# Coefficients spread by a product, guards as ScalarE biases, and weight splits placed chunk by chunk, in an attention and gated-MLP kernel

### What is the reference?

```python
def attention(q, k, v, tau):          # 1 x 6016 x 256 each; normed over the 6016 rows
    qn = q / (norm(q, axis=1) + 1e-06)
    kn = k / (norm(k, axis=1) + 1e-06)
    s = kn.transpose(0, 2, 1) @ qn / tau        # 256 x 256
    s = s - s.max(-1, keepdims=True)
    a = exp(s)
    a /= a.sum(-1, keepdims=True) + 1e-09
    return v @ a

def moe(x, w_in, w_out, a, b):        # 256 -> 2048 -> 256
    h = x @ w_in
    P = a[0] + a[1]*h + a[2]*h**2 + a[3]*h**3
    Q = 1.0 + abs(b[0])*abs(h) + abs(b[1])*h**2
    return P / (Q + 1e-6) @ w_out

def moe2(x, w_gate, w_val, w_out):    # 256 -> 1536 -> 256
    return sigmoid(x @ w_gate) * (x @ w_val) @ w_out

out = moe2(moe(attention(q, k, v, tau)))
```

### Which lines change?

- The seven coefficients are loaded to one partition by the SP queue, where before ScalarE's queue loaded them to all 128; a product with a row of ones, ahead of the tenth chunk of k^T q, spreads them into PSUM, and VectorE makes the signed copies from there.
- The guards (1e-6, 1e-9) and 1/tau leave VectorE: ScalarE's Identity with a bias adds them. tau now scales the norm of k before the reciprocal, so VectorE loses three small operations and one of 128x256.
- ScalarE runs its warm-up Sqrt (which loads the function table) ahead of `split_v(0)`, does two weight chunks before the norms and not three, one after the Exp table and one after the first m tiles; the others move by one step (chunk 4 + `now`, before 5 + `now`).
- GpSimd waits for `v_lo` before its first subtraction, then does three chunks before block 0 and not two, so the last follows at `now` = 9 and not 10.
- In block 1, the wait for all 13 low parts is divided: ScalarE waits for 11, then at step 3 for all; TensorE waits for 10 at step 3 and for all at step 4.

```diff
@@ -69,7 +69,8 @@
     W1_CHUNKS = T1 // 4
-    W1_LO_FIRST, COEF_AFTER = 2, 7
+    EARLY_HI, EARLY_LO, COEF_AFTER = 4, 3, 7
+    COEF_SPREAD_BEFORE = 9
     NORMS_BEFORE = len(KQ_CHUNKS) - 1
@@ -152,10 +153,12 @@
         small = sb("small", [P, 16])
-        k_norm, k_inv, tau_inv = small[:, 0:2], small[:, 2:4], small[:, 4:5]
+        k_norm, k_inv = small[:, 0:2], small[:, 2:4]
+        neg_tau, neg_tau_guard = small[:, 4:5], small[:, 5:6]
         neg_min, row_sum, row_inv = small[:, 6:8], small[:, 8:10], small[:, 10:12]
-        consts = sb("consts", [P, 4])
+        consts = sb("consts", [P, 6])
         c_seed, c_square = consts[:, 0:1], consts[:, 1:2]
+        norm_guard, sum_guard = consts[:, 4:5], consts[:, 5:6]
...
@@ -292,6 +298,10 @@
                     sp.dma_start(q_in[n], q_v[:, t * C:(t + w) * C]).then_inc(kq_loaded[n], 16)
+                if n == COEF_AFTER:
+                    for c0, src, w0 in ((0, coef_a, 4), (4, coef_b, 2), (6, tau, 1)):
+                        sp.dma_start(coef[0:1, c0:c0 + w0],
+                                     src.rearrange("(o c) -> o c", o=1)).then_inc(coef_in, 16)
             load_v(0)
@@ -327,6 +337,8 @@
             nc.gpsimd.memset(consts[:, 3:4], 0.0).then_inc(g_lo_ready, PAIRS)
+            nc.gpsimd.memset(norm_guard, 1e-6)
+            nc.gpsimd.memset(sum_guard, 1e-9)
             nc.gpsimd.memset(ones[:], 1.0).then_inc(consts_ready, 1)
@@ -340,14 +352,15 @@
-            for n in range(W1_LO_FIRST):
+            pool.wait_ge(v_lo_ready, 1)
+            for n in range(EARLY_LO):
                 weights_lo(n)
                 for j, now, late, old, gone, early, second, left in slots(i, first, carry, head, tail):
-                    if isinstance(i, int) and i * PAIRS + j < len(chunks) - W1_LO_FIRST:
+                    if isinstance(i, int) and i * PAIRS + j < len(chunks) - EARLY_LO:
                         pool.wait_ge(h_read, now + 1)
-                        weights_lo(W1_LO_FIRST + now)
+                        weights_lo(EARLY_LO + now)
                     if old is not None and not unsplit(old):
@@ -391,29 +404,33 @@
                                      ACT.Square).then_inc(squared, 1)
-                if n == COEF_AFTER:
-                    for c0, src, w0 in ((0, coef_a, 4), (4, coef_b, 2), (6, tau, 1)):
-                        act.dma_start(coef[:, c0:c0 + w0], src.partition_broadcast(P)).then_inc(coef_in, 16)
-            split_v(0)
-            for n in range(W1_CHUNKS - 1):
-                weights_hi(n)
             act.wait_ge(consts_ready, 1)
             nc.scalar.activation(consts[:, 2:3], consts[:, 1:2], ACT.Sqrt, scale=-1.0)
+            split_v(0)
+            for n in range(2):
+                weights_hi(n)
             act.wait_ge(norms_summed, 1)
-            nc.scalar.activation(q_inv, ps_qnorm, ACT.Sqrt).then_inc(norms_rooted, 1)
-            nc.scalar.activation(k_norm, ps_knorm, ACT.Sqrt).then_inc(norms_rooted, 1)
-            weights_hi(W1_CHUNKS - 1)
+            nc.scalar.activation(q_inv, ps_qnorm, ACT.Sqrt).then_inc(norms_squared, 1)
+            nc.scalar.activation(k_norm, ps_knorm, ACT.Sqrt).then_inc(norms_squared, 1)
+            act.wait_ge(norms_squared, 1)
+            nc.scalar.activation(q_inv, q_inv, ACT.Identity, bias=norm_guard).then_inc(norms_rooted, 1)
+            act.wait_ge(norms_squared, 2)
+            act.wait_ge(coefs_ready, 1)
+            nc.scalar.activation(k_norm, k_norm, ACT.Identity, scale=neg_tau,
+                                 bias=neg_tau_guard).then_inc(norms_rooted, 1)
             nc.scalar.activation(consts[:, 3:4], consts[:, 1:2], ACT.Exp)
+            weights_hi(2)
             for c in range(CC):
                                      accum_out=row_sum[:, c:c + 1]).then_inc(exps_ready, 1)
+            act.wait_ge(exps_ready, CC)
+            nc.scalar.activation(row_sum, row_sum, ACT.Identity, bias=sum_guard).then_inc(sums_guarded, 1)
             nc.scalar.activation(consts[:, 2:3], consts[:, 1:2], ACT.Sigmoid)
                 split_m(n)
-            weights_hi(W1_CHUNKS)
-            act.wait_ge(coefs_ready, 1)
+            weights_hi(3)
@@ -456,11 +473,13 @@
                             act.wait_ge(y_added, PAIRS)
-                            act.wait_ge(w_lo_ready, len(chunks))
+                            act.wait_ge(w_lo_ready, len(chunks) - 2)
                         wait_count(act, y_added, old + (-1))
                         split_gated(*left)
+                    if is_block(i, 1) and j == 3:
+                        act.wait_ge(w_lo_ready, len(chunks))
                     if j > 0 and early is not None:
@@ -488,8 +507,8 @@
                         nc.scalar.activation(o_sb, acc_o, ACT.Copy).then_inc(o_ready, 1)
-                    if is_block(i, 0):
-                        weights_hi(W1_CHUNKS + j + 1)
+                    if isinstance(i, int) and i * PAIRS + j < len(chunks) - EARLY_HI:
+                        weights_hi(EARLY_HI + now)
@@ -517,12 +536,12 @@
             def constants():
-                dve.wait_ge(coef_in, 48)
-                link(nc.vector.tensor_scalar(neg_a[:], coef[:, 0:4], -1.0, None, ALU.mult))
-                link(nc.vector.tensor_scalar(abs_b[:], coef[:, 4:6], -1.0, None, ALU.mult))
-                nc.vector.tensor_tensor(abs_b[:], abs_b[:], coef[:, 4:6], ALU.max).then_inc(coefs_ready, 1)
-                link(nc.vector.reciprocal(tau_inv, coef[:, 6:7]))
-                link(nc.vector.tensor_scalar(tau_inv, tau_inv, -1.0, None, ALU.mult))
+                dve.wait_ge(coef_spread, 1)
+                nc.vector.tensor_scalar(neg_a[:], ps_coef[:, 0:4], -1.0, None, ALU.mult)
+                link(nc.vector.tensor_scalar(abs_b[:], ps_coef[:, 4:6], -1.0, None, ALU.mult))
+                nc.vector.tensor_tensor(abs_b[:], abs_b[:], ps_coef[:, 4:6], ALU.max)
+                link(nc.vector.tensor_scalar(neg_tau, ps_coef[:, 6:7], -1.0, None, ALU.mult))
+                nc.vector.tensor_scalar(neg_tau_guard, neg_tau, 1e-6, None, ALU.mult).then_inc(coefs_ready, 1)
@@ -532,7 +551,7 @@
                                             ALU.add).then_inc(summed, 1)
-                if n == COEF_AFTER + 2:
+                if n == COEF_SPREAD_BEFORE:
                     constants()
@@ -542,12 +561,9 @@
             dve.wait_ge(norms_rooted, 1)
-            link(nc.vector.tensor_scalar(q_inv, q_inv, 1e-6, None, ALU.add))
             link(nc.vector.reciprocal(q_inv, q_inv))
             dve.wait_ge(norms_rooted, 2)
-            link(nc.vector.tensor_scalar(k_norm, k_norm, 1e-6, None, ALU.add))
             link(nc.vector.reciprocal(k_inv, k_norm))
-            link(nc.vector.tensor_scalar(k_inv, k_inv, tau_inv, None, ALU.mult))
             dve.wait_ge(kq_multiplied, len(KQ_CHUNKS))
@@ -556,8 +572,7 @@
                 nc.vector.tensor_copy(att_t[:, :, c * P:(c + 1) * P], ps_attt[c]).then_inc(att_t_ready, 1)
-            dve.wait_ge(exps_ready, CC)
-            link(nc.vector.tensor_scalar(row_sum, row_sum, 1e-9, None, ALU.add))
+            dve.wait_ge(sums_guarded, 1)
             nc.vector.reciprocal(row_inv, row_sum).then_inc(row_inv_ready, 1)
@@ -680,6 +695,11 @@
             for n, (t, w) in enumerate(KQ_CHUNKS):
+                if n == COEF_SPREAD_BEFORE:
+                    pe.wait_ge(consts_ready, 1)
+                    pe.wait_ge(coef_in, 48)
+                    nc.tensor.matmul(ps_coef, ones[0:1, :], coef[0:1, 0:7], start=True,
+                                     stop=True).then_inc(coef_spread, 1)
                 if n == NORMS_BEFORE:
@@ -770,6 +790,8 @@
                     if is_block(i, 1) and j == 3:
+                        pe.wait_ge(w_lo_ready, len(chunks) - T2 // 4)
+                    if is_block(i, 1) and j == 4:
                         pe.wait_ge(w_lo_ready, len(chunks))
                         gate_and_value(*early)
```

More of the change, by code:

```diff
@@ L166, in attention_rational_gated_kernel @@
         ps_knorm, ps_qnorm = ps[:, 2, 0:CC], ps[:, 3, 0:C]
+        ps_coef = ps[:, 4, 0:7]
         M_BANKS = (2, 3, 6, 7)
         ps_attt = [ps[:, 6 + c, 0:C].rearrange("p (a b) -> p a b", a=CC) for c in range(CC)]
-        coef_in, ident0, ident_ready = sem("coef_in"), sem("ident0"), sem("ident_ready")
+        coef_in, coef_spread = sem("coef_in"), sem("coef_spread")
+        ident0, ident_ready = sem("ident0"), sem("ident_ready")
+        norms_squared, sums_guarded = sem("norms_squared"), sem("sums_guarded")
         consts_ready, coefs_ready = sem("consts_ready"), sem("coefs_ready")
```

### What does the profiler show before the change?

The page is one execution under the profiler, slowest core; times in us unless marked ns, Lnnn a source line. Parts: engine busy times, 40 slices in busy tenths (PEclk is TensorE's granted clock), DMA queues, the critical chain, the costliest instruction groups (busy, mean ns, idle before and its releaser), DMA issues.

```text
span 1229.8 us, 19453 instructions
## 1 busy us (share of the span) xinstructions
PE 1194.0 (97%) x6734; PEld 1165.9 (95%) x6734; DVE 1077.1 (88%) x1378; ACT 881.7 (72%) x1260; POOL 251.3 (20%) x144
## 2 busy tenths in 40 slices
PE   8888699999999999999999999999999999999998
PEld 7655699999999999999999999999999999999998
DVE  7689899999898999999899989989899999989842
ACT  6677676778686777778677777767677777768632
POOL 0133321212121212122122121212122121212110
PEclk9999999999999999999999999999999999999999
DMA  9902000000000000000000000000000000000000
GB/s 319 317 17 77 1 1 14 13 13 13 13 13 12 0 13 13 13 13 13 13 13 0 13 13 13 13 13 13 13 0 13 13 13 13 13 0 13 1 14 13
DMA packets 16148, 33.82 MB, mean 27 GB/s; under 512 B 1792, under 2 KB 6400, under 8 KB 16128
## 3 DMA queue, kind: packets, MB, share of 16 engines
q1 hardware_dynamic: 14832, 32.51, 7.7%
q10 hardware_dynamic: 1296, 1.05, 0.3%
HBM read 27.40 MB, written 6.16 MB: 27 GB/s over the span
## 4 chain that ended last, share of the span: by engine, by line
PE 91%; DVE 4%; ACT 2%; issue 1%; DMA 1%; POOL 0%; SPq 0%; ACTq 0%; DVEq 0%; POOLq 0%
PE ps L657 17%; PE ps L655 17%; PE ps L656 17%; PE ps L726 7%; PE ps L727 7%; PE ps L728 7%; PE ps L760 5%; PE ps L762 5%; PE ps L761 5%; PE ps L688 2%; DMA before<-in_moe_w_out 1%; ACT work L447 1%; DVE work L581 1%; DVE work L614 1%; DVE work L638 1%
## 5 line engine op out<-in xcount | busy, mean ns | idle before, releaser
L355 POOL TENSOR_TENSOR g_parts<-work,g_parts 128x752 fp32r<-128x752 f32 x120 | 218.7, 1822 | 819.3 <-ACT g_parts L461 819.3
L447 ACT ACTIVATE work<-ps,neg_a 128x752 f32<-128x752 f32 x128 | 125.4, 980 | 149.8 <-PE ps L657 87.9
L655 PE MATMUL ps<-v_hi,m_hi 128*128 128x376 f32 x512 | 173.2, 338 | 18.5 <-DVE m_lo L507 7.1
L657 PE MATMUL ps<-v_hi,m_lo 128*128 128x376 f32 x512 | 173.0, 338 | 0.0
L656 PE MATMUL ps<-v_lo,m_hi 128*128 128x376 f32 x512 | 171.8, 336 | 0.0
L726 PE MATMUL ps<-g_parts,w_hi 128*128 128x376 f32 x480 | 160.6, 334 | 0.0
L727 PE MATMUL ps<-g_parts,w_hi 128*128 128x376 f32 x480 | 160.0, 333 | 0.0
L728 PE MATMUL ps<-g_parts,w_lo 128*128 128x376 f32 x480 | 159.4, 332 | 0.0
L614 DVE TENSOR_TENSOR work<-work,ps 128x752 f32<-128x752 f32 x128 | 119.6, 935 | 43.9 <-ACT work L450 41.9
L483 ACT ACTIVATE work<-work,consts 128x752 f32<-128x752 int32 x128 | 117.6, 919 | 50.4 <-DVE work L638 50.4
L569 DVE TENSOR_TENSOR work<-work,ps 128x376 f32<-128x376 f32 x192 | 103.8, 541 | 52.7 <-PE ps L657 39.9
(11 more groups left out here) (100 smaller groups left out, 2839.1 us busy)
## 6 DMA issues: line engine op xcount, KB each, us to landing
work<-in_v SPq DMA_DIRECT2D x16, 376.0 KB, 3.0
out<-work SPq DMA_DIRECT2D x16, 376.0 KB, 2.3
kq<-in_k SPq DMA_DIRECT2D x9, 512.0 KB, 4.8
kq<-in_q SPq DMA_DIRECT2D x9, 512.0 KB, 5.9
before<-in_moe_w_out SPq DMA_DIRECT2D x5, 512.0 KB, 7.7
before<-in_moe_w_in SPq DMA_DIRECT2D x8, 256.0 KB, 7.6
before<-in_moe_w_gate SPq DMA_DIRECT2D x2, 512.0 KB, 10.0
before<-in_moe_w_val SPq DMA_DIRECT2D x2, 512.0 KB, 6.9
```

The source lines that it names most:

```text
L355: nc.gpsimd.tensor_tensor(g_lo[n], g[n], as_f32(g_hi[n]), ALU.subtract).then_inc(g_lo_ready, 1)
L447: nc.scalar.activation(poly[n], ps_h, ACT.Identity, scale=neg_a[:, 3:4], bias=neg_a[:, 2:3])
L655: nc.tensor.matmul(dst, l_hi, r_hi, start=(n == 0), stop=False)
L657: last = nc.tensor.matmul(dst, l_lo, r_hi, start=False, stop=(n == len(parts) - 1))
```

### How fast was the old version?

| what | value |
|---|---|
| time, median of 3 | 1231.52 us (1231.31 to 1232.96) |
| profiled execution | 1231.63 us, span 1229.8 us |
| TensorE busy, granted clock | 1194.0 us (97% of the span), 0.994 |
| VectorE, ScalarE, GpSimd busy | 1077.1, 881.7, 251.3 us |
| chain that ended last | TensorE 91%, VectorE 4%, ScalarE 2%, issue 1%, DMA 1% |

### What happened to the run time?

The edit saved 0.56% of the run time.

| | before | after |
|---|---|---|
| time, median of 6 | 1232.12 us (1231.31 to 1235.07) | 1225.91 us (1224.95 to 1227.08) |
| profiled execution, its span | 1231.63 us, 1229.8 us | 1227.08 us, 1225.3 us |
| mean granted clock of TensorE, profiled | 0.994 | 0.994 |

The ratio is 0.9944, 95% interval 0.9931 to 0.9957: faster by 0.56%, about 6.9 us (5.3 to 8.5). The profiled execution of after is the slowest of its six, so its span shows less than that, 4.5 us.

The account below looks back on a forecast made before the run. TensorE, busy without a gap from 150 us, sets the rate, so what is won in the first 150 us should reach the end nearly whole: 1231.5 - 2.2 - 2.6 = 1226.7 us, 8 times in 10 between 1224.3 and 1229.6.

Parts of the forecast that it names:

- Block 1: ScalarE's split of g in block 1: its 2.6 us wait for the last low part goes, saving 2.6 us.
- The scores: From the norms to the scaling of the scores: scaling starts 3.0 us earlier, less 0.8 us, so 2.2 us gained.
- The deduction: In the score chain: 0.8 us taken off the 3.0 us because GpSimd now subtracts beside VectorE throughout.
- The clock: TensorE's granted clock, 0.90 in the scores' stretch: may give a little back, counted as nothing.
- The coefficients: Loading of the coefficients: saves nothing visible, as TensorE fills that stretch.
- The risk named: Score chain's VectorE operations stretch beside GpSimd, costing about 2 us net; block 1's wait only replaced: about 1234 us; slower 0.03.

### Why was the prediction right, and where its terms were off?

The change was forecast to bring 4.8 us, to 1226.7 us; it measured 1225.91 us and a ratio of 0.9944, a gain of 5.3 to 8.5 us. So the time came within 0.8 us of the forecast, but the gain was larger than forecast, and the terms erred in both directions.

**The main cause** is that in the first 150 us, where chains of dependent operations and waits decide, the scores come earlier and one wait in block 1 goes; from 150 us TensorE is busy without a gap, and what is won by then reaches the end. In the traces the scaling of the scores starts at 52.33 us before and 48.97 after, and ScalarE's step 2 to step 3 of block 1 takes 10.50 and 7.78 us. The profiled executions add up so: after is 3.29 us ahead when block 0 begins, loses 1.25 up to step 2 of block 1 to the clock, wins 2.06 from step 2 to step 4, and holds 4.1 us from there on. That this is near the forecast's 4.8 is in part luck: the scores brought more than forecast, block 1 less, and the clock took some back.

**Block 1, forecast 2.6 us: right in mechanism, some 0.5 us too large.** ScalarE had waited 2.6 us for GpSimd's last weight subtraction, while TensorE waited 5.0; the forecast priced ScalarE's wait, rightly, as TensorE in the kernel after still waits 4.7 us there, for VectorE. Two measures were to end it: GpSimd makes a third weight part before block 0, and the wait for all 13 parts is divided. With both undone the wait of 2.59 us was back and the kernel took 1227.8 us at a ratio of 0.9965, by which the two are worth 2.6 us (1.9 by the medians). The traces of the kernels before and after settle it: step 2 to step 3 became 2.7 us shorter, but TensorE, without a gap by then, made ScalarE wait at step 4 and took 0.66 back, so step 2 to step 4 went from 17.72 to 15.66 us, a gain of 2.1 us. The forecast credited the two measures together. They are two remedies for one wait: with the divided waits alone undone step 2 to step 3 stayed at 7.78 us (ratio 0.9937), and with the third early chunk alone undone it lost 0.9 us that the next step gave back (ratio 0.9956, which by itself doesn't settle it; 15.89 us from step 2 to step 4 does).

**The scores, forecast 2.2 us: right in mechanism, too small.** The forecast took the scaling to start 3.0 us earlier and deducted 0.8 us for GpSimd's subtractions beside it. It started 3.36 us earlier: 3.08 us less from the norms' product to the scaling (6.74 before, 3.66 after), and the norms 0.28 us earlier in that execution. All of it was there when block 0 began. The deduction was the mis-sized term: it measured nothing. The reciprocal took 1.75 us and the scaling 0.48 us, with and without GpSimd beside them. The forecast had generalized from one operation, the subtraction for v, which took 3.10 us beside GpSimd and 0.93 in after, ahead of it. What gets held depends on the kind of operation. With the guards of the norms and 1/tau put back on VectorE, each TENSOR_SCALAR ended just behind the GpSimd subtraction that was running, the last after 2.06 us on 2 elements a partition, the reciprocals ran as always, and the kernel took 1231.08 us (ratio 0.9984). In the kernel before, q's guard had been held so too: it began at 48.96 us, GpSimd ended at 49.69, the guard at 49.84. So moving the guards was not only a matter of their own durations: VectorE lost just the operations that GpSimd, with a third subtraction in that very stretch, would have held. This fits the Trainium skill's page "SBUF — State Buffer", section "Who interferes with whom": by it, a VectorE operation with two inputs in SBUF (against a GpSimd one that reads SBUF), or one such as tensor_scalar in its two-port mode, is blocked until GpSimd's instruction is done if that one was first, and one with at most one SBUF input outside that mode is not. The traces agree in the times, though they don't show the mode: 3.10 us for the one with two SBUF inputs, 0.93, 0.41 and 2.06 us for TENSOR_SCALAR, and an unchanged 0.48 us for the scaling, with one input in PSUM.

**Of the two parts of the scores, each is needed.** ScalarE's order (table load and a third weight split out of the way) is 2.03 us between the norms and the scaling; with it undone the kernel took 1230.34 us (ratio 0.9970). With the guards back on VectorE the scaling started 2.63 us later. The two overlap with one another and with the end of k^T q at 48.57 us, so they don't add.

**The clock, counted as nothing: it was worth some 2 us by the medians.** Before, TensorE idled 5.19 us ahead of the transposes and the clock was down for the first tiles of m; after, it idles 2.11 us, and in three of five traces with that gap the clock stayed at full and the way from the scaling to the first polynomial took 8.1 us and not 9.3 to 9.6. In the profiled execution of after the clock fell there too, and again just ahead of step 1 of block 1. So its span shows 4.5 us where the medians show 6.2. The executions on record bear this out: at an equal mean granted clock of 0.994 after took 1226.39 and 1227.08 us and before 1230.0 to 1230.95, some 4 us more; but half of the six of after had 0.996 or more (1224.95 to 1225.43 us), and 24 of 28 of before had 0.993 or less. The 2 us is an estimate, the 6.2 us less those 4. With the guards on VectorE the time rose by some 4.9 us, though the scaling was only 2.63 us late: the gap was 5.08 us again, the granted clock from 45 to 65 us was 0.83 (0.91 in after), and block 0 began 3.45 us later. That the shorter gap is what kept the clock up is supported by eight traces (down in three of three at 4.1 us or more, in two of five at 2.11) and wasn't tested by changing the gap alone; the kernel before, with 5.19 us of idleness, lost no more there than after did (9.53 and 9.60 us).

**The coefficients, forecast as nothing:** open. With their old path the norms' product started at 45.60 us against 44.91 to 45.31 with the new one, and the ratio was 0.9952 (0.9933 to 0.9970), but block 0 began at 58.56 us, and at 58.57 with the new path. A gain of some 0.7 us at the norms is possible and isn't shown.

**The risk named** (every VectorE operation beside GpSimd stretched, 1234 us) is real for the operations that the change took off VectorE (0.41 and 2.06 us for what took 0.17 and 0.23), and didn't come true for those it left there.

### What carries over to other kernels?

When a stretch is bound by a chain of small operations, see what else its engine has queued ahead of them (a table load, a bulk split) and which operations a neighbour engine can hold; move those kinds, and leave the others. Before two remedies for one wait are both paid for in code, look up in the trace when the awaited thing ends: here it ended at 130.4 us and was asked for at 134.8, so one was idle. Look also at what limits the step behind a wait that goes: here TensorE did, and took 0.66 of 2.7 us back. And a shorter gap on TensorE may bring back more than its own length: here a stretch of 8.1 us at full clock took 9.3 to 10.4 us in the five traces in which the clock fell.

### What did the runs show of the hardware?

- A TENSOR_SCALAR on VectorE that begins while GpSimd subtracts two SBUF tensors ended only after that subtraction, in the four cases seen: 0.88 and 0.93 us on 128x256, 0.41 and 2.06 us on 128x2, where the two small ones took 0.17 and 0.23 us without it. RECIPROCAL (1.75 us) and a SCALAR_TENSOR_TENSOR with one PSUM input (0.48 us) took the same with GpSimd busy and idle.
- TensorE's granted clock, of the levels 1.2 and 2.4 GHz, was at the lower one after idle gaps of 4.1 to 5.2 us in three of three traces, from the first transpose on (0.42 to 0.48 us each), and after 2.11 us in two of five, there only once the first transposes had run at full speed; the same twelve matmuls took 2.76 to 5.32 us. Kernels with the same code in that stretch differed in it (4.05 us in after, 2.76 in one that was the same up to block 1), so one trace doesn't say what a gap costs. The Trainium skill's page "TensorE: Matmul & The Clock Gate", in Part 1, says of the ramp at a kernel's start that it is "run-variable"; no run here compares that ramp, and what these traces show to vary is the fall behind a gap.
